# Attention decay as four extra rows of the score matmul, and the sigmoid taken from tanh

## The chip, the core and the metric

The kernel runs on one core of a Trainium2 chip. The metric is the device time of one launch in microseconds. A core has five engines with programs of their own: TensorE (PE, its weight loads shown as PEld), VectorE (DVE), ScalarE (ACT), GpSimd (POOL) and SyncE (SP), which here issues all transfers through its queue (SPq). Engines wait for each other by semaphores that the kernel sets by hand.

## The reference

Three layers follow each other: causal attention with a forget gate (4 batches of 8 heads, 576 positions, head size 64), a gated feed-forward layer (512 to 1536 to 512), and a layer of 8 experts (512 to 1024 to 512) whose mixing weights come from eight rounds of row and column normalization.

```
scores = q @ k.T / 8
cum    = cumsum(log(clip(f, 1e-4, 1)))            # one row of 576 for each head
scores = where(causal, -1e9, scores + cum[:, None] - cum[None, :])
attn   = exp(scores - max) ; attn /= attn.sum + 1e-9
x      = attn @ v                                  # 2304 tokens x 512
g, val = x @ w_gate, x @ w_val
x      = (g * 1/(1+exp(-g)) * val) @ w_out
P      = exp(x @ w_route - max), 8 rounds of row and column normalization
out    = sum over e of P[:, e] * (relu(x @ w1[e]) @ w2[e])
```

## The kernel before

All arithmetic keeps about fp32 precision: an operand is split into a high and a low part of type fp32r, and a product is made of the passes high x high, high x low and low x high. ACT writes the high part (a copy), DVE or POOL the low part (raw minus high).

**Attention, one head.** q and k are loaded twice over, into partitions 0 to 63 and 64 to 127 of `qk_raw` (L457). ACT writes their high parts (`qk_hi`, L660), DVE turns the second copy of k into its low part (`k_lo`, L805) and POOL writes q's low part (`q_lo`, L582). A score tile is then two matmuls over 128 rows (L1010): q high against k high and k low in one, q low against the same in the other. Work goes in four units, S0 to S3. For each unit POOL prepares a tile `decay` (L568): the negated sums of the head, loaded from DRAM into all 128 partitions (`neg_cum_rows`, L472), plus the row's own sum (`cum_col_head`, L561), times 8; a second instruction, an affine select (L576), writes the causal mask into its diagonal block. DVE adds `decay` to the scores in PSUM and takes the row maximum (`bias`, L774), ACT takes the exponentials and their sums (L646), DVE divides (`norm`, L784 to L792), PE transposes (T0 to T3, L1027), ACT and DVE split the result (L654, L798), and PE multiplies with v (P0, P1, L1049), from which ACT and DVE write x high and low (L671, L811).

**Gated layer.** In each of 12 steps for a batch, PE makes two gate products and two value products (items G and V, L981), ACT takes `sigmoid` of the gate product (L696), DVE multiplies it with the gate (L841) and with the value (L846) and splits the result (L852, L855), and PE multiplies with the output weights (items Y), which DVE adds up (L827, L830). The weights `g_raw` are loaded in pieces and split by ACT (L681) and POOL (L589).

**Order.** The order of items is written out by hand. Batch 0's attention runs alone (`ALONE_ORDER`, about 0 to 118 us), then in three stages the gated layer of one batch runs beside the attention of the next (`ORDERS`, `FIRST_ORDER`, about 118 to 640 us; the first two stages are two passes of one loop), then the gated layer of batch 3 alone, then the experts. Every engine walks the same list; the table `LAG` says how many items behind PE it does its own part. SP walks it too: at S0 of a head it issues the next head's q and k after `k_lo` and `q_lo` of this head, and a further head's negated sums; at T2 the next head's v, after `v_lo` (L612) of this head; weights at some G and Y items.

**Exponentials and sigmoids.** Exp and Sigmoid are in different tables of ACT. Where one follows the other, an `ACT_TABLE_LOAD` stands ahead of it; the rows of the profile put it on the line of the function that needs it (L646 or L696).

Of the kernel before, what the change touches and what calls it, by code (L numbers as in the profile page):

```python
# [53 lines left out]
MASKED = -1.0e9  # L54

# [17 lines left out]
CONSTANTS = 10  # L73
# [73 lines left out]
def tail():  # L147
# [12 lines left out]
       "silu": (1, 1), "value": (1, 1), "gated_lo": (2, 3), "x2_lo": (2, 3), "decay": (1, 1),  # L160
# [18 lines left out]
def build(nc, qk, v_main, v_tail, forget, w_gated, w_route, w_expert, out):  # L179
    with ExitStack() as ctx:  # L180
# [13 lines left out]
        NCB = [None, None]  # L194
        o = O_W
        DEC = at("decay", o, [PARTS, SCORES], F32); o += 4 * SCORES
# [3 lines left out]
        NCB[1] = at("neg_cum_rows1", o, [PARTS, SEQ], F32); o += 4 * SEQ  # L200
        VH = at("v_hi", o, [PARTS, NT, 3 * HD], F32R); o += 12 * NT * HD
        VL = at("v_lo", o, [PARTS, NT, 3 * HD], F32R); o += 12 * NT * HD
        QKS = at("qk_split", o, [PARTS, 3, SEQ], F32R); o += 12 * SEQ
# [12 lines left out]
        NCB[0] = at("neg_cum_rows0", o, [PARTS, SEQ], F32); o += 4 * SEQ  # L216
# [4 lines left out]
        ONES = at("ones_row", O_H + 8 * SEQ, [HEADS, SEQ], F32)  # L221
# [13 lines left out]
        CQ = at("cum_col", o, [PARTS, NT, HEADS], F32); o += 4 * NT * HEADS  # L235
        CQH = at("cum_col_head", o, [PARTS, 2, 8], F32); o += 64
# [11 lines left out]
        SIG = at("sigmoid", o, [PARTS, GF, GC], F32)  # L248
# [21 lines left out]
        nck_dram = nc.dram_tensor("neg_cum", [HEADS, SEQ], F32, kind="Internal").ap()  # L270
# [4 lines left out]
        s_cum = sem("cum_done"); s_nck = sem("neg_cum_done"); s_nckd = sem("neg_cum_in_dram")  # L275
        s_cqt = sem("cum_turned"); s_cq = sem("cum_col_done"); s_idz = sem("ident_zeroed"); s_seen = sem("wait_seen"); s_vz = sem("v_tail_zeroed")
        s_qk = sem("qk_loaded"); s_v = sem("v_loaded")
        s_nb = [sem("neg_cum_loaded0"), sem("neg_cum_loaded1")]
        s_qkhi = sem("qk_hi_done"); s_klo = sem("k_lo_done"); s_qlo = sem("q_lo_done")
        s_vhi = sem("v_hi_done"); s_vlo = sem("v_lo_done")  # L280
        s_cqh = sem("cum_col_picked"); s_dsum = sem("decay_summed"); s_dec = sem("decay_done")
# [9 lines left out]
        s_gp = sem("gate_product"); s_vp = sem("value_product"); s_sig = sem("sigmoid_done")  # L291
# [157 lines left out]
        def _(sp):  # L449
# [18 lines left out]
            def load_cum(i, j):  # L468

                h = heads(i, j, 1, 0)  # L470
                need(sp, s_dsum, heads(i, j, NU, -NU))
                sp.dma_start(NCB[j % 2][:], nck_dram[bass.ds(h, 1), :].to_broadcast([PARTS, SEQ]))\  # L472
                    .then_inc(s_nb[j % 2], 16)
# [11 lines left out]
            sp.wait_ge(s_nck, 1)  # L485
            sp.dma_start(nck_dram, FG[:]).then_inc(s_nckd, 16)
            sp.wait_ge(s_nckd, 16)
            load_cum(-1, 0)
            load_cum(-1, 1)

            def work(i, lag, kind, a, b):
                if lag:
                    return
                if first_batch(i) and (kind, b) == ("S", 1) and a < 3:

                    if a == 1:
                        load_gv(0)
                    if a == 2:
                        load_go(0)
                        sp.wait_ge(s_cqt, 1)  # L500
# [39 lines left out]
        def _(pool):  # L540
            pool.memset(IDN[:], 0.0).then_inc(s_idz, 1)
            pool.memset(ONE[:], 1.0).then_inc(s_const, 1)
            for t in (VH, VL):
                for c in (0, 2 * HD):
# [3 lines left out]
                               pattern=[[-1, PARTS]], channel_multiplier=1).then_inc(s_const, 1)  # L548
            pool.wait_ge(s_const, CONSTANTS)
# [3 lines left out]
            pool.wait_ge(s_cq, 1)  # L553

            def decay(i, j, u):

                par = j % 2
                need(pool, s_bias, heads(i, j, NU, u + 1 - NU))
                if u == 0:
                    settle(pool)  # L560
                    pool.tensor_copy(CQH[:, par, 0:NT], CQ[:, :, bass.ds(heads(i, j, 1, 0), 1)].rearrange(  # L561
                        "p t a -> p (t a)")).then_inc(s_cqh, 1)
                    pool.wait_ge(s_cqh, heads(i, j, 1, 1))
                    pool.wait_ge(s_nb[par], heads(i, j - par, 8, 16))
                settle(pool)
                for t in UNITS[u]:
                    r = ROWS[t]
                    last = pool.tensor_scalar(DEC[0:r, POS[t]:POS[t] + KEYS[t]], NCB[par][0:r, 0:KEYS[t]],  # L568
                                              CQH[0:r, par, t:t + 1], INV_SCALE, ALU.add, ALU.mult)
                last.then_inc(s_dsum, 1)  # L570
                pool.wait_ge(s_dsum, heads(i, j, NU, u + 1))
                settle(pool)
                for t in UNITS[u]:
                    r = ROWS[t]
                    diag = DEC[0:r, POS[t] + KEYS[t] - r:POS[t] + KEYS[t]]
                    last = pool.affine_select(out=diag, in_=diag, compare_op=ALU.is_ge, fill=INV_SCALE * MASKED,  # L576
                                              base=0, pattern=[[-1, r]], channel_multiplier=1)
                last.then_inc(s_dec, 1)

            def q_lo(i, j):  # L580
                pool.wait_ge(s_qkhi, heads(i, j, 1, 1))
                pool.tensor_tensor(QKS[:, 2, :], QKRAW[:, 0, :], QKS[:, 0, :].bitcast(F32), ALU.subtract)\  # L582
                    .then_inc(s_qlo, 1)
# [17 lines left out]
            for u in range(NU):  # L601
                decay(-1, 0, u)

            def work(i, lag, kind, a, b):
                if kind == "S" and head_exists(i, a + 1) and behind(i, lag, "decay"):
                    decay(i, a + 1, b)

# [25 lines left out]
        def _(act):  # L633
            act.wait_ge(s_clip, 1)
            act.activation(CUM[:], FG[:], ACT.Ln).then_inc(s_ln, 1)
            act.wait_ge(s_wr, 16)
# [20 lines left out]
            def qk_hi(i, j):  # L657
                act.wait_ge(s_qk, heads(i, j, 32, 32))
                need(act, s_score, heads(i, j, NU, 0))
                act.activation(QKS[:, 0:2, :], QKRAW[:], ACT.Copy).then_inc(s_qkhi, 1)  # L660

# [25 lines left out]
            def work(i, lag, kind, a, b):  # L687
# [58 lines left out]
        def _(dve):  # L746

            dve.memset(VRAW[TAIL:PARTS, FULL, :], 0.0).then_inc(s_vz, 1)
            dve.memset(ONES[:], 1.0).then_inc(s_const, 1)
            dve.memset(CQ[TAIL:PARTS, FULL, :], 0.0).then_inc(s_const, 1)  # L750
            for t in (PTH, PTL):
                dve.memset(t[TAIL:PARTS, PT_LEN - TAIL:PT_LEN].bitcast(F32), 0.0).then_inc(s_const, 1)
            dve.wait_ge(s_f, 16)
            dve.tensor_scalar(FG[:], FG[:], 1e-4, 1.0, ALU.max, ALU.min).then_inc(s_clip, 1)
            dve.wait_ge(s_ln, 1)
            dve.wait_ge(s_const, CONSTANTS)
            dve.tensor_tensor_scan(CUM[:], ONES[:], CUM[:], 0.0, ALU.mult, ALU.add).then_inc(s_cum, 1)
            dve.wait_ge(s_cum, 1)
            dve.tensor_scalar(FG[:], CUM[:], -1.0, None, ALU.mult).then_inc(s_nck, 1)

            dve.wait_ge(s_cqt, 1)
            dve.tensor_copy(CQ[:, 0:FULL, :], bank(0, FULL * HEADS).rearrange("p (t h) -> p t h", h=HEADS))
            dve.tensor_copy(CQ[0:TAIL, FULL, :], PS[0:TAIL, FULL * HEADS:NT * HEADS]).then_inc(s_cq, 1)

            def bias(i, j, u):
# [4 lines left out]
                dve.wait_ge(s_dec, heads(i, j, NU, u + 1))  # L770
                settle(dve)
                for t in UNITS[u]:
                    r, n = ROWS[t], KEYS[t]
                    last = dve.tensor_tensor_reduce(  # L774
                        out=PRB[0:r, POS[t]:POS[t] + n], in0=PS[0:r, score_at(i, j, t):score_at(i, j, t) + n],
                        in1=DEC[0:r, POS[t]:POS[t] + n], scale=-1.0 / INV_SCALE, scalar=3.0e38,
# [460 lines left out]
```

## Time and profile before

| | |
|---|---|
| time, median of 3 runs | 2366.37 us (2363.8 to 2369.8) |
| span of the profiled execution | 2368.0 us; the page gives no time around it |
| PE busy | 2293.5 us, 97% of the span |
| DVE, ACT, POOL busy | 1072.7, 736.8 and 584.4 us |
| chain that ended last, by engine | PE 87%, DVE 5%, issue 3%, ACT 2%, DMA 1%, POOL 1% |
| granted TensorE clock, mean | 0.990 |

The page's slices show two halves of different kind. Up to about 640 us DVE, ACT and POOL are each busy for half to nine tenths of a slice, beside PE; from there on PE is at nine tenths or more in every slice and the others at one to four tenths. In the second slice and the first the granted clock is at 7 and 9 tenths, later at 9 or 10.

### The profile page before, as it was taken

Reading aid. Unit: us, or ns where it says so; the run is one execution under the profiler, and the core shown is the slowest. Engines: PE = TensorE matmul, PEld = TensorE weight load, DVE = VectorE, ACT = ScalarE, POOL = GpSimd, SP = SyncE. Lnnn points to the kernel's source line nnn. Section 1 sums busy time; section 2 is a strip of 40 time slices with the busy share of each in tenths; the row PEclk is TensorE's granted clock in tenths of the full one; section 3 lists DMA queues with packets and bytes.
Section 4 is the critical chain, followed back from the end, with each engine's and each line's share of the span. In section 5 each row is a group of like instructions: output and inputs, shape, how many; then the busy total and the mean of one; then the engine's idle time right before and its main releaser. Section 6 shows DMA issues by size and latency. Waiting matters only on the chain.

```text
span 2368.0 us, 35578 instructions
## 1 busy us (share of the span) xinstructions
PE 2293.5 (97%) x13143; PEld 2124.8 (90%) x13143; DVE 1072.7 (45%) x2389; ACT 736.8 (31%) x1443; POOL 584.4 (25%) x637
## 2 busy tenths in 40 slices
PE   5799999999999999999999999999999999999999
PEld 4699999999999899999899989989989998999998
DVE  7889889889764353322222222222222222222222
ACT  5677778778521211111111111111111111111110
POOL 6666566666351101001010010100101010010100
PEclk9799999999999999999999999999999999999999
DMA  4333333333320010000101010010010001001001
GB/s 137 88 99 113 102 99 115 92 104 102 145 81 10 1 37 1 36 1 36 37 1 36 1 37 36 1 37 1 36 37 1 36 1 37 1 36 36 1 24 57
DMA packets 29120, 111.68 MB, mean 47 GB/s; under 512 B 6096, under 2 KB 10192, under 8 KB 23824
## 3 DMA queue, kind: packets, MB, share of 16 engines
q1 hardware_dynamic: 28944, 109.23, 14.7%
q8 instruction: 123, 2.02, 0.3%
q14 instruction: 53, 0.43, 0.1%
HBM read 104.42 MB, written 4.79 MB: 46 GB/s over the span
## 4 chain that ended last, share of the span: by engine, by line
PE 87%; DVE 5%; issue 3%; ACT 2%; DMA 1%; POOL 1%; DVEq 0%; SPq 0%; POOLq 0%; ACTq 0%
PE psum L981 84%; PE psum L1049 2%; PE psum L1027 1%; DMA qk_raw<-qk 1%; DVE gated_hi L852 1%; DVE probs L774 1%; DVE probs_t_lo L798 1%; DVE probs L792 0%; ACT probs L646 0%; DVE qk_split L805 0%; DVE gated_lo L855 0%; POOL decay L568 0%; DVE x L830 0%; DVE xl L811 0%; ACT L646 0%
## 5 line engine op out<-in xcount | busy, mean ns | idle before, releaser
L733 ACT ACTIVATE hidden_hi<-psum 128x384 fp32r<-128x384 f32 x384 | 189.0, 492 | 1329.4 <-PE psum L981 1329.3
L981 PE MATMUL psum<-xh,u_hi 128*128 128x384 f32 x1536 | 516.0, 336 | 14.0 <-issue 14.0
L981 PE MATMUL psum<-xh,u_lo 128*128 128x384 f32 x1536 | 515.5, 336 | 0.0
L981 PE MATMUL psum<-xl,u_hi 128*128 128x384 f32 x1536 | 515.0, 335 | 0.0
L923 DVE SCALAR_TENSOR_TENSOR hidden_lo<-psum,hidden_hi 128x384 fp32r<-128x384 f32 x384 | 214.1, 558 | 618.0 <-ACT hidden_hi L733 618.0
L597 POOL TENSOR_TENSOR u_lo<-u_raw,u_hi 128x1024 fp32r<-128x1024 f32 x64 | 153.6, 2400 | 1355.5 <-ACT u_hi L685 1347.9
L981 PE MATMUL psum<-u_hi,hidden_lo 128*128 128x512 f32 x1152 | 450.1, 391 | 0.0
L981 PE MATMUL psum<-u_lo,hidden_hi 128*128 128x512 f32 x1152 | 449.9, 390 | 0.0
L981 PE MATMUL psum<-u_hi,hidden_hi 128*128 128x512 f32 x1152 | 448.7, 390 | 0.0
L961 DVE SCALAR_TENSOR_TENSOR acc<-psum,route_p,acc 128x512 f32<-128x512 f32 x252 | 189.2, 751 | 480.3 <-PE psum L981 480.3
L981 PEld LDWEIGHTS psum<-xl,u_hi 128*128 128x128 f32 x1536 | 289.2, 188 | 17.7 <-issue 14.3
L981 PEld LDWEIGHTS psum<-xh,u_hi 128*128 128x128 f32 x1536 | 289.4, 188 | 4.7 <-issue 0.8
L981 PEld LDWEIGHTS psum<-xh,u_lo 128*128 128x128 f32 x1536 | 289.3, 188 | 0.0
L981 PEld LDWEIGHTS psum<-u_hi,hidden_lo 128*128 128x128 f32 x1152 | 216.2, 188 | 45.3
L981 PEld LDWEIGHTS psum<-u_lo,hidden_hi 128*128 128x128 f32 x1152 | 216.2, 188 | 43.1
L981 PEld LDWEIGHTS psum<-u_hi,hidden_hi 128*128 128x128 f32 x1152 | 216.3, 188 | 42.9
L981 PE MATMUL psum<-xh,g_hi 128*128 (+1 forms) x768 | 230.8, 301 | 5.5 <-DVE x L830 2.1
L981 PE MATMUL psum<-xh,g_lo 128*128 (+1 forms) x768 | 226.1, 294 | 0.0
L981 PE MATMUL psum<-xl,g_hi 128*128 (+1 forms) x768 | 226.1, 294 | 0.0
L589 POOL TENSOR_TENSOR g_lo<-g_raw,g_hi 128x512 fp32r<-128x512 f32 x144 | 192.5, 1349 | 90.2 <-ACT g_hi L681 89.9
L981 PEld LDWEIGHTS psum<-xh,g_hi 128*128 128x128 f32 x768 | 144.1, 188 | 8.2 <-issue 3.1
L981 PEld LDWEIGHTS psum<-xl,g_hi 128*128 128x128 f32 x768 | 144.2, 188 | 0.3
(102 smaller groups left out, 2925.5 us busy)
## 6 DMA issues: line engine op xcount, KB each, us to landing
u_raw<-w_expert SPq DMA_DIRECT2D x16, 2048.0 KB, 8.3
g_raw<-w_gated SPq DMA_DIRECT2D x24, 1024.0 KB, 5.2
qk_raw<-qk SPq DMA_DIRECT2D x64, 288.0 KB, 4.3
g_raw<-w_gated SPq DMA_DIRECT2D x24, 512.0 KB, 3.6
neg_cum_rows<-neg_cum SPq DMA_DIRECT2D x32, 288.0 KB, 4.5
out<-acc SPq DMA_DIRECT2D x18, 256.0 KB, 2.0
v_raw<-v_main SPq DMA_DIRECT2D x32, 128.0 KB, 2.1
v_raw<-v_tail SPq DMA_DIRECT2D x32, 16.0 KB, 2.1
```

Source lines behind the costliest of these rows:

```text
L589: pool.tensor_tensor(GLO[g % 2][:, w], GRAW[g % 2][:, w], GHI[g % 2][:, w].bitcast(F32), ALU.subtract).then_inc(s_glo, 1)
L597: pool.tensor_tensor(lo[:, k * n:k * n + n], raw[:, k * n:k * n + n], hi[:, k * n:k * n + n].bitcast(F32), ALU.subtract).then_inc(s_lo, 1)
L733: act.activation(HH[:, hb, f, :], bank(f, CH), ACT.Relu).then_inc(s_hh, 1)
L774: last = dve.tensor_tensor_reduce(out=PRB[0:r, POS[t]:POS[t] + n], in0=PS[0:r, score_at(i, j, t):score_at(i, j, t) + n], in1=DEC[0:r, POS[ ...
L798: last = dve.tensor_tensor(lo, src, hi.bitcast(F32), ALU.subtract)
L852: dve.tensor_copy(GHH[:, a % 2, b, :], HR[:, b, :]).then_inc(s_ghh, 1)
L923: dve.scalar_tensor_tensor(out=HL[:, hb, f, :], in0=bank(f, CH), scalar=0.0, in1=HH[:, hb, f, :].bitcast(F32), op0=ALU.max, op1=ALU.subtract)\
L961: dve.scalar_tensor_tensor(out=acc, in0=y, scalar=PM[:].rearrange("p e t -> p (e t)")[:, bass.ds(e * NTOK + TPC * c + t, 1)], in1=acc, op0 ...
L981: last = pe.matmul(out_ap, a, b, start=start and i == 0, stop=stop and i == len(passes) - 1)
L1027: last = pe.transpose(PS[0:n, off:off + r], PRB[0:r, POS[t] + a:POS[t] + a + n], IDN[0:r, 0:r])
L1049: last = pe.matmul(PS[:, at + q - q0:at + q1 - q0], v, p, start=x == 0, stop=x == len(passes) - 1, skip_group_check=True)
```

## The change

Two edits are made at once. Matmuls stay the same in number and shape.

**The decay** becomes part of the second score matmul. q low (64 rows) gets four more rows: 8 times the cumulative sum as high and low part, and two rows of ones; its partner, which was k high and k low, becomes k high (64 rows) with two rows of ones and the two negated parts; the other rows are zero. So the matmul adds 8 x (sum of the row minus sum of the column). The term q low x k low is no longer computed. What DVE adds is now one constant tile `causal_mask` of 128 x 640, made once. The buffers of q and k are doubled.

- At the start: sums are split and negated (ACT, DVE), written to DRAM in two transfers, and loaded back for each head as two transfers of 4 rows (`load_cum`). Five more memsets and the mask are new; the transposes of the sums on PE are gone.
- For each head: POOL's `decay` is gone altogether; `q_lo` handles 64 partitions. The load of 288 KB of negated sums is gone. New is a transfer from SBUF to SBUF that copies k high (64 x 576) beside the four rows (`copy_k`), issued by SP at S3 after `qk_hi` of the next head. PE's first score matmul of a head waits for it and for the four rows.

**The sigmoid** becomes (1 + tanh(g/2))/2: ACT takes Tanh with scale 0.5, and the two multiplications of DVE become scalar_tensor_tensor instructions, (tanh + 1) x gate and (0.5 x value) x that.

```diff
@@ SP @@
-                need(sp, s_dsum, heads(i, j, NU, -NU))
-                sp.dma_start(NCB[j % 2][:], nck_dram[bass.ds(h, 1), :].to_broadcast([PARTS, SEQ]))
+                need(sp, s_score, heads(i, j, NU, -NU))
+                for dst, rows in ((QK2, cumq_dram), (QK3, cumk_dram)):
+                    sp.dma_start(dst[par][HD:HD + 4, :].bitcast(F32), rows[bass.ds(h, 1)].rearrange(
+                        "a r s -> r (a s)")).then_inc(s_cr[par], 16)
+            def copy_k(i, j):
+                par = j % 2
+                sp.wait_ge(s_qkhi, heads(i, j, 1, 1))
+                sp.dma_start(QK3[par][0:HD, :].bitcast(F32), QK1[par][0:HD, 1, :].bitcast(F32))\
+                    .then_inc(s_kd[par], 16)
...
-            sp.wait_ge(s_nck, 1)
-            sp.dma_start(nck_dram, FG[:]).then_inc(s_nckd, 16)
-            sp.wait_ge(s_nckd, 16)
+            sp.wait_ge(s_cl, 1)
+            sp.dma_start(cumq_dram, CUMQ[:].bitcast(F32)).then_inc(s_cd, 16)
+            sp.wait_ge(s_cneg, 1)
+            sp.dma_start(cumk_dram, CUMK[:].bitcast(F32)).then_inc(s_cd, 16)
+            copy_k(-1, 0)
+            sp.wait_ge(s_cd, 32)
+            sp.wait_ge(s_const, CONSTANTS)
             load_cum(-1, 0)
-            load_cum(-1, 1)
...
-                    if head_exists(i, a + 2):
-                        load_cum(i, a + 2)
+                    if head_exists(i, a + 1):
+                        load_cum(i, a + 1)
+                if (kind, b) == ("S", 3) and head_exists(i, a + 1):
+                    copy_k(i, a + 1)
@@ ACT @@
+            act.wait_ge(s_cum, 1)
+            act.activation(CUMQ[:, 0, :], CUM[:], ACT.Copy, scale=INV_SCALE).then_inc(s_ch, 1)
...
-                    act.activation(SIG[:, b, :], bank(RING + 2 * b, GC), ACT.Sigmoid).then_inc(s_sig, 1)
+                    act.activation(SIG[:, b, :], bank(RING + 2 * b, GC), ACT.Tanh, scale=0.5).then_inc(s_sig, 1)
@@ DVE @@
+            dve.memset(CUMQ[:, 2:4, :].bitcast(F32), 1.0).then_inc(s_const, 1)
+            dve.memset(CUMK[:, 0:2, :].bitcast(F32), 1.0).then_inc(s_const, 1)
...
+            for t in QK2 + QK3:
+                dve.memset(t[HD:PARTS, :].bitcast(F32), 0.0).then_inc(s_const, 1)
...
-                        in1=DEC[0:r, POS[t]:POS[t] + n], scale=-1.0 / INV_SCALE, scalar=3.0e38,
+                        in1=MASK[0:r, m:m + n], scale=-1.0 / INV_SCALE, scalar=3.0e38,
...
-                    dve.tensor_tensor(HR[:, b, :], bank(RING + 2 * b, GC), SIG[:, b, :], ALU.mult)\
+                    dve.scalar_tensor_tensor(out=HR[:, b, :], in0=SIG[:, b, :], scalar=1.0,
+                                             in1=bank(RING + 2 * b, GC), op0=ALU.add, op1=ALU.mult)\
...
-                    dve.tensor_tensor(HR[:, b, :], bank(RING + 1 + 2 * b, GC), HR[:, b, :], ALU.mult)\
+                    dve.scalar_tensor_tensor(out=HR[:, b, :], in0=bank(RING + 1 + 2 * b, GC), scalar=0.5,
+                                             in1=HR[:, b, :], op0=ALU.mult, op1=ALU.mult).then_inc(s_hr, 1)
@@ PE @@
+                    pe.wait_ge(s_kd[par], heads(i, j - par, 8, 16))
+                    pe.wait_ge(s_cr[par], heads(i, j - par, 16, 32))
...
-                                     [(QKS[:, w, PARTS * t:PARTS * t + r], k) for w in (0, 2)], True, True)
+                                     [(QK1[par][:, 0, q], QK1[par][:, 1, a:a + n]),
+                                      (QK2[par][:, q], QK3[par][:, a:a + n])], True, True)
```

ACT's instructions near the head of the loop that holds the first two shared stages, before: between the sigmoids stand an exponential and two loads of a table.

```order
L652 REGISTER_ALU
L654 ACTIVATE probs_t_hi<-psum 128x3x128
L642 REGISTER_ALU
L646 ACT_TABLE_LOAD
L646 ACTIVATE probs,prob_sum<-probs,neg_max 64x576
L658 REGISTER_ALU
L660 ACTIVATE qk_split<-qk_raw 128x1152
L695 REGISTER_ALU
L696 ACT_TABLE_LOAD
L696 ACTIVATE sigmoid<-psum 128x288
```

The same place after the change:

```order
L645 REGISTER_ALU
L647 ACTIVATE probs_t_hi<-psum 128x3x128
L635 REGISTER_ALU
L639 ACTIVATE probs,prob_sum<-probs,neg_max 64x576
L651 REGISTER_ALU
L314 REGISTER_ALU
L653 ACTIVATE qk_split_60<-qk_raw 128x1152
L688 REGISTER_ALU
L689 ACTIVATE half_tanh<-psum 128x288
```

Both loads are gone; in ACT's whole list two are left, ahead of the first Ln and of the first Exp.

POOL in the attention of batch 0, from the end of head 1's decay, before: `q_lo` and `v_lo` stand between pieces of decay.

```order
L582 TENSOR_TENSOR qk_split<-qk_raw,qk_split 128x576
L568 TENSOR_SCALAR decay<-neg_cum_rows_57,cum_col_head 128x512
L576 AFFINE_SELECT decay<-decay 128x128
L612 TENSOR_TENSOR v_lo<-v_raw,v_hi 128x5x64
L568 TENSOR_SCALAR decay<-neg_cum_rows_57,cum_col_head 64x576
L576 AFFINE_SELECT decay<-decay 64x64
```

After, the same stretch and the head ahead of it (the numbers behind names tell two buffers of one kind apart):

```order
L571 TENSOR_TENSOR route_split<-route_raw,route_split 128x4x8
L578 TENSOR_TENSOR q_lo_cum_59<-qk_raw,qk_split_58 64x576
L578 TENSOR_TENSOR q_lo_cum_61<-qk_raw,qk_split_60 64x576
L603 TENSOR_TENSOR v_lo<-v_raw,v_hi 128x5x64
L578 TENSOR_TENSOR q_lo_cum_59<-qk_raw,qk_split_58 64x576
```

Nothing stands ahead of `q_lo` and `v_lo` any more but each other.

SP in the same stage, from the second load of q and k, before:

```order
L457 DMA qk_raw<-qk 64x1152 x2
L472 DMA neg_cum_rows_70<-neg_cum 128x576
L463 DMA v_raw<-v_main 128x256
L465 DMA v_raw<-v_tail 64x64
L457 DMA qk_raw<-qk 64x1152 x2
```

And after, with the numbers of the buffers, so that the two heads can be told apart:

```order
L460 DMA qk_raw_63<-qk 64x1152 x2
L476 DMA q_lo_cum1_61<-cum_q 4x576
L476 DMA k_hi_cum1_87<-cum_k 4x576
L483 DMA k_hi_cum1_87<-qk_split1_60 64x576
L466 DMA v_raw_98<-v_main 128x256
L468 DMA v_raw_98<-v_tail 64x64
L460 DMA qk_raw_63<-qk 64x1152 x2
```

One large transfer has become two small ones, and the copy of k high (L483) stands ahead of the load of v, where it waits for `qk_hi`.

## Rows read from the trace of the kernel before

**Rows 1.** Stretches in us: length, busy time of each engine (instructions), clock, DMA.
```profile
0.00:118.00 118.00, 78.23 (x416) 67.61 (x417) 91.06 (x284) 69.16 (x180) 77.40 (x143) 0.84 0.41 113
118.00:640.00 522.00, 506.09 (x3807) 494.28 (x3806) 451.54 (x1198) 388.38 (x759) 315.29 (x402) 1.00 0.36 108
640.00:2368.00 1728.00, 1709.13 (x8924) 1562.90 (x8922) 530.12 (x907) 279.23 (x507) 191.74 (x93) 1.00 0.07 24
```

**Rows 2.** Waits of PE, 118 to 640 us: total, times, longest.
```profile
PE psum L1027 <- DVE xl L811: 4.0, 5, 1.1
...
PE psum L981 <- POOL g_lo L589: 1.0, 1, 1.0
```

**Rows 3.** Groups by line: count, busy us, mean ns, idle before.
```profile
L646 ACT ACT_TABLE_LOAD x48 | 61.6, 1283 | 0.9
L696 ACT ACT_TABLE_LOAD x48 | 61.6, 1283 | 3.4 <-issue 2.5
...
L568 POOL TENSOR_SCALAR decay<-neg_cum_rows,cum_col_head 128x128 f32<-128x128 f32 (+4 forms) x160 | 97.0, 606 | 58.3 <-DVE neg_max L774 41.5 <-POOL cum_col_head L561 7.7 <-DMA neg_cum_rows<-neg_cum 0.6
```

**Rows 4.** Chain of waits: table loads, first and last of eleven (start, us).
```profile
138.08 1.28 ACT L696
...
602.78 1.28 ACT L646
```

**Rows 5.** Timeline of ACT near 485 us: start, us, instruction.
```profile
483.98 1.28 ACT L646 ACT_TABLE_LOAD   x1
485.27 0.62 ACT L646 ACTIVATE probs<-probs,neg_max 128x384 f32<-128x384 f32 x1
```

**Rows 6.** Timeline of the start: constants, sums, first scores, first bias.
```profile
1.10 0.54 DVE L749 MEMSET ones_row<- 32x576 f32 x1 [0.17 <-issue]
...
3.94 1.35 DVE L757 TENSOR_TENSOR_SCAN cum<-ones_row,cum 32x576 f32<-32x576 f32 x1 [0.75 <-ACT cum L635]
...
10.43 2.92 PE L981 MATMUL psum<-qk_split 128*128 128x128 f32 x9 [4.35 <-POOL qk_split L582]
...
12.90 0.29 DVE L774 CUSTOM_DVE_ANT_0 probs<-psum,decay 128x128 f32<-128x128 f32 x1 [3.87 <-POOL decay L576]
```

**Rows 7.** Timeline: scores of head 1, `v_lo`, load of head 2.
```profile
23.46 2.72 PE L981 MATMUL psum<-qk_split 128*128 128x128 f32 x8 [0.69 <-DVE qk_split L805]
23.53 0.86 POOL L612 TENSOR_TENSOR v_lo<-v_raw,v_hi 128x320 fp32r<-128x320 f32 x1
...
25.37 1.18 SPq L457 DMA_DIRECT2D qk_raw<-qk  x2
```

**Rows 8.** Chain of waits, 60 to 118 us, one turn of a head's loop.
```profile
71.88 5.28 DMA qk_raw<-qk
...
77.18 1.17 ACT qk_split L660
...
82.77 2.46 PE psum L981 x8
```

**Rows 9.** Timeline of a head in the first shared stage.
```profile
189.57 0.34 SPq L476 DMA_DIRECT2D g_raw<-w_gated  x1
...
190.85 1.15 ACT L660 ACTIVATE qk_split<-qk_raw 128x1152 fp32r<-128x1152 f32 x1
...
195.56 0.62 PE L981 MATMUL psum<-qk_split 128*128 128x128 f32 x4
```

**Rows 10.** Transfers by line: count, KB each, median us to landing.
```profile
g_raw<-w_gated SPq DMA_DIRECT2D x24, 1024.0 KB, 5.2
qk_raw<-qk SPq DMA_DIRECT2D x64, 288.0 KB, 4.3
...
v_raw<-v_main SPq DMA_DIRECT2D x32, 128.0 KB, 2.1
```

**Rows 11.** Groups by line: DVE's two kinds of instruction on a product in PSUM.
```profile
L923 DVE SCALAR_TENSOR_TENSOR hidden_lo<-psum,hidden_hi 128x384 fp32r<-128x384 f32 x384 | 214.1, 558 | 618.0 <-ACT hidden_hi L733 618.0
...
L846 DVE TENSOR_TENSOR gated_raw<-psum,gated_raw 128x288 f32<-128x288 f32 x96 | 43.5, 453 | 16.5 <-PE psum L981 15.8
```

More of the change, by code:

```diff
@@ L54 @@
 MASKED = -1.0e9
+WIDE = 512 + PARTS
 CH = 384
@@ L72 @@
 UW = KT * UF * PARTS + UF * DM
-CONSTANTS = 10
+CONSTANTS = 15
 ESTEPS = NUNIT * NC
@@ L159 @@
        "turned_lo": (0, 1), "x_lo": (0, 1), "add": (0, 1), "norm": (2, 2), "k_lo": (3, 3),
-       "silu": (1, 1), "value": (1, 1), "gated_lo": (2, 3), "x2_lo": (2, 3), "decay": (1, 1),
+       "silu": (1, 1), "value": (1, 1), "gated_lo": (2, 3), "x2_lo": (2, 3),
        "q_lo": (0, 1), "v_lo": (0, 2), "g_lo": (1, 1)}
@@ L199, in build @@
         PTL = at("probs_t_lo", o, [PARTS, PT_LEN], F32R); o += 4 * PT_LEN
-        NCB[1] = at("neg_cum_rows1", o, [PARTS, SEQ], F32); o += 4 * SEQ
         VH = at("v_hi", o, [PARTS, NT, 3 * HD], F32R); o += 12 * NT * HD
         VL = at("v_lo", o, [PARTS, NT, 3 * HD], F32R); o += 12 * NT * HD
-        QKS = at("qk_split", o, [PARTS, 3, SEQ], F32R); o += 12 * SEQ
+        QK1, QK2, QK3 = [], [], []
+        for i in range(2):
+            QK1.append(at(f"qk_split{i}", o, [PARTS, 2, SEQ], F32R)); o += 8 * SEQ
+            QK2.append(at(f"q_lo_cum{i}", o, [PARTS, SEQ], F32R)); o += 4 * SEQ
+        QK3.append(at("k_hi_cum0", o, [PARTS, SEQ], F32R)); o += 4 * SEQ
         QKRAW = at("qk_raw", o, [PARTS, 2, SEQ], F32); o += 8 * SEQ
@@ L220, in build @@
         CUM = at("cum", O_H + 4 * SEQ, [HEADS, SEQ], F32)
-        ONES = at("ones_row", O_H + 8 * SEQ, [HEADS, SEQ], F32)
+        CUMQ = at("cum_q_rows", O_H + 8 * SEQ, [HEADS, 4, SEQ], F32R)
+        CUMK = at("cum_k_rows", O_H + 24 * SEQ, [HEADS, 4, SEQ], F32R)
         URAW, ULO, UHI = [], [], []
@@ L468, in load_cum @@
             def load_cum(i, j):
-                h = heads(i, j, 1, 0)
-                need(sp, s_dsum, heads(i, j, NU, -NU))
-                sp.dma_start(NCB[j % 2][:], nck_dram[bass.ds(h, 1), :].to_broadcast([PARTS, SEQ]))\
-                    .then_inc(s_nb[j % 2], 16)
+                h, par = heads(i, j, 1, 0), j % 2
+                need(sp, s_score, heads(i, j, NU, -NU))
[7 more added lines that the diff above has]
+                    .then_inc(s_kd[par], 16)
             def load_gv(g):
@@ L548, in _ @@
                                pattern=[[-1, PARTS]], channel_multiplier=1).then_inc(s_const, 1)
+            pool.memset(MASK[:], 0.0).then_inc(s_idz, 1)
+            pool.wait_ge(s_idz, 2)
+            diag = MASK[:, WIDE - PARTS:WIDE]
+            pool.affine_select(out=diag, in_=diag, compare_op=ALU.is_ge, fill=INV_SCALE * MASKED, base=0,
+                               pattern=[[-1, PARTS]], channel_multiplier=1).then_inc(s_const, 1)
             pool.wait_ge(s_const, CONSTANTS)
@@ L552, in _ @@
                                ALU.subtract).then_inc(s_rl, 1)
[L553 to L578, printed above, removed]
             def q_lo(i, j):
                 pool.wait_ge(s_qkhi, heads(i, j, 1, 1))
-                pool.tensor_tensor(QKS[:, 2, :], QKRAW[:, 0, :], QKS[:, 0, :].bitcast(F32), ALU.subtract)\
-                    .then_inc(s_qlo, 1)
+                par = j % 2
+                need(pool, s_score, heads(i, j, NU, -NU))
+                pool.tensor_tensor(QK2[par][0:HD, :], QKRAW[0:HD, 0, :], QK1[par][0:HD, 0, :].bitcast(F32),
+                                   ALU.subtract).then_inc(s_qlo, 1)
             def g_lo(i, g, piece):
@@ L600, in _ @@
             q_lo(-1, 0)
-            for u in range(NU):
-                decay(-1, 0, u)
             def work(i, lag, kind, a, b):
-                if kind == "S" and head_exists(i, a + 1) and behind(i, lag, "decay"):
-                    decay(i, a + 1, b)
                 if (kind, b) == ("S", 3) and head_exists(i, a + 1) and behind(i, lag, "q_lo"):
@@ L658, in qk_hi @@
                 act.wait_ge(s_qk, heads(i, j, 32, 32))
-                need(act, s_score, heads(i, j, NU, 0))
-                act.activation(QKS[:, 0:2, :], QKRAW[:], ACT.Copy).then_inc(s_qkhi, 1)
+                need(act, s_score, heads(i, j, NU, -NU))
+                act.activation(QK1[j % 2][:], QKRAW[:], ACT.Copy).then_inc(s_qkhi, 1)
             def v_hi(i, j):
@@ L769, in bias @@
                 dve.wait_ge(s_score, heads(i, j, NU, u + 1))
-                dve.wait_ge(s_dec, heads(i, j, NU, u + 1))
                 settle(dve)
@@ L985, in _ @@
             pe.wait_ge(s_const, CONSTANTS)
-            pe.wait_ge(s_cum, 1)
-            for t in range(NT):
-                last = pe.transpose(PS[0:ROWS[t], HEADS * t:HEADS * t + HEADS],
-                                    CUM[:, PARTS * t:PARTS * t + ROWS[t]], IDN[0:HEADS, 0:HEADS])
-            last.then_inc(s_cqt, 1)
-            pe.wait_ge(s_cq, 1)
             def scores(i, j, u):
+                par = j % 2
                 if u == 0:
```

49 lines of the change are left out of this document (24 added, 25 removed).

## The prediction, made before the changed kernel ran

> **What bounds the kernel now.** I read the busy times by stretch first, to see in which part of the program anything can be won [rows 1]. From 640 us on, PE is busy for 1709.1 of 1728.0 us, and nothing that the change touches runs there (the tail of the gated layer and the experts); the change must earn its gain in the first 640 us. Those are two stages of different kind. In the stage alone (118 us) PE is busy for 78.2 us only, at a granted clock of 0.84, so 39.8 us of it are waits. In the three shared stages (522 us) PE is busy for 506.1 us at full clock: 15.9 us of idle time are all that faster helpers can give back there. DVE is busy for 451.5 of these 522 us, ACT for 388.4, POOL for 315.3, so DVE is the helper nearest to being a bound itself.
>
> The waits of PE come second: what released it last [rows 2]. In the shared stages it is nearly always DVE, mostly x low (4.0 us in 5 waits, the longest 1.1), and POOL once (1.0 us). So neither ACT nor POOL holds PE directly, but through what DVE waits for. That is why I read the chain of waits third: on it stand eleven whole table loads, between 138 and 603 us [rows 4]. With 1.28 us each they are 14.1 us. They come in seven places, one to three close together.
>
> **The change part by part.** The sum is made against the profiled execution. For it the page shows the span alone, 2368.0 us, and nothing around it; this is 1.6 us above the median of the runs and inside their spread.
>
> *Table loads, gone.* 48 + 48 loads of 1.283 us, 123.2 us of ACT [rows 3]; the new order of ACT has none between Tanh and Exp. What is off the chain earns nothing. Bounds: 0, if DVE's own queue is late in their place, to 14.1 us, the loads on the chain, which also nearly exhausts PE's 15.9 us. At each of the seven places PE's wait at the end is what can be won, and the one that repeats most is 1.1 us at the longest [rows 2]. I take 7 x 1.1, rounded: -8 us.
>
> A load costs ACT its own duration and no more: one begins at 483.98, takes 1.28, and the exponential behind it starts at 485.27 [rows 5]. The Trainium skill says otherwise ("ScalarE: Activation LUTs", section "What ACT_TABLE_LOAD costs"): to the 1283 ns, which these rows confirm, it adds about 1380 ns for a drain, about 2.66 us for each switch. By that, an estimate from that page, eleven switches would weigh 29 us, more than PE's idle time, and this term would be its cap, -15.9 us. No such gap stands in the trace, so the term stays.
>
> *Tanh for Sigmoid, and DVE's two multiplications.* The ACTIVATE keeps its shape. 192 tensor_tensor instructions of 453 ns turn into scalar_tensor_tensor [rows 11]. The nearest row of that kind is 558 ns for 384 columns; scaled to 288 columns it is 419 ns. So they lie between 419 and 558 ns, from -7 to +20 us of DVE, spread over all four gated stages and mostly beside PE's own work. I take 0.
>
> *Decay on POOL, gone.* The sums alone are 97.0 us [rows 3], the selects beside them shorter. On PE's side POOL's share in the shared stages is 1.0 us [rows 2]. Against that, DVE loses time where POOL works at the same moment; most of it meets the weights' low parts, which stay. Bounds 0 to 3 us; I take -1.5.
>
> In the stage alone POOL's queue matters more. The scores of head 1 start at 23.46, right after `k_lo`, which with `q_lo` is all that the next load of q and k needs. But SP stands before the load of v, which waits for `v_lo`; that ends at 24.39, late behind pieces of decay, and the load of q and k is issued only at 25.37 [rows 7]: 1.9 us lost. The loop of a head is load (5.28), `qk_hi` (1.17), the rest of the head to the next scores (82.77 less 78.35 is 4.4) and so on [rows 8]; a later load is a later head. For the seven heads after this one I count 0.3 us each for shorter queues. Together -4 us; bounds +2 (nothing won, and the additional issues of SP delay the load) to -10 (1.2 a head).
>
> *The start.* Constants come before the sums: two memsets of twice 576 columns in place of one of 0.54 us [rows 6], +1.6, though most of it passes while the forget gate is being loaded; four of 64 x 576, 4 x 0.54 = 2.2. The scan, 3.94 before, starts at about 6.2. Then a copy, a subtraction and a negation (2.3 together by estimate, three scans of 1.35 at most), two writes of 288 KB (3.4, between the 2.1 us of a v load and the 4.3 of a q, k load [rows 10]), 0.5 for issues and two loads of 4 rows (2.1, as the v load). First scores: 6.2 + 1.35 + 2.3 + 3.4 + 0.5 + 2.1 = 15.9, against 10.43. Before, the first bias stood still for decay until 12.90; now it follows its scores by about 1.5, at 17.4: +4.5. Of that 0.8 returns, since bias no longer waits for decay within the head. Together +3.7; bounds +1 to +6.
>
> *The copy of k high.* New on the way from `qk_hi` to the scores. In the stage alone it has 4.4 us (78.35 to 82.77 [rows 8]). In the shared stages, in the head shown, 3.56 us (192.00 to 195.56 [rows 9]). It moves 147 KB; a v load (128 KB) lands after 2.1 us, a load of 288 KB after 4.3 [rows 10]. At 2.2 it is hidden; `k_lo` and `q_lo` hide it, and if they were faster, the copy would be the last. At 4.3 it would cost 0.7 in each of 24 heads, 18 us. But a weight load of 1024 KB is issued at 189.57, lands after 5.2 us at 194.8 on the same queue, and the copy comes behind it, about when PE is ready. I take +1; bounds 0 to +18. Queued behind the copy on SP are v, which ACT takes only after the head's scores, and pieces of weights. The loads of sums shrink from 288 KB to 18 KB a head, which frees the queue.
>
> Sum: -8 - 1.5 - 4 + 3.7 + 1 = -8.8 us; 2368.0 becomes 2359.2, and with the 1.6 us to the median, 2357.6 us.
>
> **Rivals.**
> 1. *Everything returns.* All 15.9 us of the shared stages, a full us for each of 8 heads alone, the start at +2: 2366.4 - 15.9 - 8 + 2 = 2344. For it: eleven loads on the chain; doubled buffers of q and k, and idle ACT and POOL, so that bursts are caught up. Against it: most of PE's waits are single passes from PE over ACT and DVE back, which take their time on idle engines too.
> 2. *DVE takes the place.* It has work for 451.5 of 522 us [rows 1] and none of it goes. The loads then earn 2 us, the stage alone 2, the start takes 4: 2366. For it speaks that PE's waits name DVE; against it that DVE itself waited behind those loads on the chain.
> 3. *The copy is late.* It sits in the place of `q_lo` as the last thing that the scores wait for, behind weight loads on one queue. Its price is 0 up to 3.56 us behind `qk_hi` and 24 us for each us beyond; the change loses from 3.9 us on (8.8 / 24 = 0.37). At 4.3 it is +18 in place of +1: 2374.6, slower. For it: SBUF to SBUF is not in this trace, and 64 rows on one side; against it: the size, nearer to the v load.
>
> That Tanh would need a table of its own is excluded by the order of instructions.
>
> **How the numbers follow.** 0.3%, 7 us, is about what a measurement of this kernel tells from none: faster is below 2359.3, slower above 2373.5. Forecast 0.50, with a range of its own from 2353 to 2364; rival 1 0.17; rival 2 0.19; rival 3 0.14. Of the forecast's half 0.30 is below 2359.3, so faster is 0.30 + 0.17 = 0.47, same 0.20 + 0.19 + 0.01 = 0.40, slower 0.13. The range for 8 in 10 reaches from 2347 to 2371: it leaves out the far half of rival 1 and most of rival 3.
>
> **What would show it.** No table load between 118 and 640 us, and ACT's busy time in that stretch near 270 us; PE's busy time unchanged in the whole, its idle time in the stretch near 7 us in place of 15.9; POOL without decay; first scores near 16 us; the stage alone of unchanged length within a few us; transfers of the copy that land about 2.2 us after their issue. Wrong would be: waits of PE's weight loads or matmuls for the copy that sum to more than 5 us; first scores after 18 us; or scalar_tensor_tensor rows at 500 ns and more, with PE waiting for them.

## The result, and the profile after

| kernel | median, us | lowest to highest | ratio to before, 95% interval |
|---|---|---|---|
| before | 2366.53 | 2363.8 to 2369.8 (4 runs) | |
| changed | 2345.68 | 2344.66 to 2346.21 (4 runs) | 0.9905 (0.9892 to 0.9918) |

The changed kernel is faster by 20.9 us, where 8.8 were forecast, and lies below the range. Its profiled execution took 2343.6 us, 24.4 less than that of before. By stretch (columns as in [rows 1]):

```profile
0.00:118.00 118.00, 75.13 (x394) 64.68 (x395) 94.78 (x283) 68.31 (x178) 32.24 (x37) 0.84 0.39 103
118.00:640.00 522.00, 512.65 (x3863) 501.39 (x3863) 454.89 (x1212) 270.62 (x668) 214.31 (x160) 1.00 0.35 105
640.00:2343.60 1703.60, 1700.07 (x8885) 1555.11 (x8883) 523.20 (x899) 276.37 (x502) 187.63 (x90) 1.00 0.07 24
```

ACT and POOL lost what they should in the middle stretch, and PE's idle time there fell from 15.9 to 9.4 us. But in the last stretch, of which the forecast said that the change touches nothing there, it fell from 18.9 to 3.5 us. (The tail of the gated layer has the new multiplications too, but its length did not change.) Stage by stage, from the starts of the first matmuls in the traces (us; "shared" is the sum of the three shared stages, the tail of the gated layer takes 111.5 in every run):

| kernel | first scores | first gated product | shared | experts to the end |
|---|---|---|---|---|
| before | 10.4 | 115.5 | 512.8 | 1628.2 |
| changed | 15.8 | 117.5 | 505.7 | 1608.8 |
| difference | +5.4 | +2.0 | -7.2 | -19.4 |

So four fifths of the gain came in the experts. There PE's waits name it. Before, 640 us to the end (what released PE: total us, times, longest):

```profile
PE psum L981 <- issue: 14.0, 5, 3.3
PE psum L1159 <- DVE route_p L883: 1.6, 2, 1.4
```

After:

```profile
PE psum L1155 <- DVE route_p L882: 0.3, 1, 0.3
```

"Issue" is idle time for which the profile shows no releaser. The five waits stand at the five back jumps of the experts' loop. PE's timeline at the first of them, before (start, us, instruction):

```profile
1163.80 0.39 PE L981 MATMUL psum<-u_hi,hidden_lo 128*128 128x512 f32 x1
1166.64 0.33 PE L981 MATMUL psum<-xh,u_hi 128*128 128x384 f32 x1 [2.45 <-issue]
```

And after, where the next matmul follows after 0.23 us:

```profile
1156.97 0.39 PE L980 MATMUL psum<-u_hi,hidden_lo 128*128 128x512 f32 x1
1157.20 0.33 PE L980 MATMUL psum<-xh,u_hi 128*128 128x384 f32 x1
```

Behind two of these gaps the granted clock fell to half (1.2 of 2.4 GHz) for 3.4 us. Before, three stretches around the fourth gap (columns as in [rows 1]); the loss is about 1.7 us each time, an estimate from half of 3.4 us:

```profile
1770.00:1773.00 3.00, 1.55 (x9) 1.54 (x9) 0.00 (x0) 0.00 (x0) 0.00 (x0) 0.95 0.86 339
1773.00:1776.00 3.00, 3.00 (x11) 3.00 (x10) 0.56 (x1) 0.49 (x1) 0.00 (x0) 0.50 0.68 289
1776.00:1779.00 3.00, 3.00 (x19) 3.00 (x18) 0.56 (x1) 0.49 (x1) 0.00 (x0) 0.98 0.00 0
```

14.0 for the gaps, 3.4 for the clock and 1.3 for the shorter wait on DVE are 18.7 of the 19.4 us. The last of the three can't be put down to the change: two runs of one kernel (the version with both gains, below) have 1.6 us and 0.3 us for that wait. The page's queue of instruction transfers (packets, MB, share) also differs, by one packet of 16 KB for each of the five jumps. Before:

```profile
q8 instruction: 123, 2.02, 0.3%
```

After:

```profile
q8 instruction: 118, 1.93, 0.3%
```

The other rows that answer to the forecast, after. Table loads [rows 3] and DVE's two products [rows 11], by line:

```profile
L626 ACT ACT_TABLE_LOAD x1 | 1.3, 1283 | 0.7 <-PEq L1226 0.7
L639 ACT ACT_TABLE_LOAD x1 | 1.3, 1283 | 0.0
...
L845 DVE SCALAR_TENSOR_TENSOR gated_raw<-psum,gated_raw 128x288 f32<-128x288 f32 x96 | 43.6, 454 | 21.1 <-PE psum L980 20.4
L839 DVE SCALAR_TENSOR_TENSOR gated_raw<-half_tanh,psum 128x288 f32<-128x288 f32 x96 | 42.9, 447 | 27.6 <-ACT half_tanh L689 25.4 <-issue 1.8
```

First scores and first bias [rows 6], timeline:

```profile
15.80 0.44 PE L980 MATMUL psum<-qk_split 128*128 128x128 f32 x1 [15.80 <-DMA k_hi_cum<-cum_k]
...
17.20 0.29 DVE L772 CUSTOM_DVE_ANT_0 probs<-psum,causal_mask 128x128 f32<-128x128 f32 x1 [5.07 <-PE psum L980]
```

The copy of k high, transfers by line, 118 to 640 us (count, KB, median us to landing):

```profile
k_hi_cum<-qk_split SPq DMA_DIRECT2D x23, 144.0 KB, 2.3
```

### The profile page after: what moved, and what is told of

It is laid out like the page before. It is cut to its first block, busy times and chain, and to the rows that moved or that the text cites. A ratio compares the mean times of both kernels' runs of the same rounds, so it can differ in the third digit from the quotient of the medians.

```text
span 2343.6 us, 34757 instructions
## 1 busy us (share of the span) xinstructions
PE 2287.9 (98%) x13138; PEld 2121.2 (91%) x13138; DVE 1072.9 (46%) x2392; ACT 615.3 (26%) x1348; POOL 434.2 (19%) x287
## 4 chain that ended last, share of the span: by engine, by line
PE 91%; DVE 5%; issue 2%; ACT 1%; DMA 1%; DVEq 0%; POOL 0%; SPq 0%; ACTq 0%
PE psum L980 87%; PE psum L1045 2%; PE psum L1023 1%; DVE probs L772 1%; DVE probs L790 1%; DMA qk_raw<-qk 1%; DVE probs_t_lo L796 1%; DVE x L828 0%; DVE qk_split L803 0%; DVE xl L809 0%; ACT qk_split L653 0%; DVE prob_rec L785 0%; ACT probs L639 0%; DVE gated_hi L851 0%; DVE gated_lo L854 0%
```

## The experiments

Theory A: PE fetches its program in blocks of 16 KB, and the edits moved the loop's first instruction from the last places of a block to the first places of the next. Counted in the two programs, a matmul as two instructions, PE's part ahead of the loop is longer by 23 after the change. The Trainium skill ("Runtime: NRT & Kernel Launch", section "Instruction fetch mechanics") gives 256 instructions for such a block and says that a taken branch whose target isn't in the engine's window stalls until that block is fetched; the 16 KB agree with the packets above, the stall only in part, since the changed kernel jumps five times without one.

**Moving the loop and nothing else.** `settle(pe)` is one semaphore increment that nobody waits for. It is put ahead of PE's first wait, 23 times in the kernel before, 233 (256 less 23) and 193 times in the changed one:

```
+            for _ in range(23):
+                settle(pe)
             pe.wait_ge(s_const, CONSTANTS)
```

> The kernel before, with 23 semaphore increments at the start of PE's program, ahead of all its work; nothing else is changed. They move all later instructions of PE by 23 places, so that the loop of the experts starts where it starts in the changed kernel. Theory A (where the loop's first instructions lie in PE's 16 KB blocks of instructions decides): the five gaps of 2.6 to 3.7 us behind the loop's jumps are gone, and the experts take about 18 us less; about 2348 us. Rival B (the experts became faster by something that the two edits changed, such as traffic, ACT's or POOL's load, or the clock): no difference from before, 2364 to 2369 us, with the five gaps where they are.

> The changed kernel, with 233 semaphore increments at the start of PE's program, where PE waits for the first load anyway; nothing else is changed. 233 is 256 less 23, so the experts' loop starts at the same place in a block of 256 instructions as in the kernel before. Theory A: five gaps of 2.6 to 3.7 us come up behind the loop's jumps, and the experts are about 18 us longer; about 2364 us. Rival B: unchanged, 2344 to 2347 us (up to 3 us more if the start of PE is held up by the increments).

> The changed kernel with 193 increments at the start of PE's program in place of the 233 that brought back the five gaps of 2.5 to 2.9 us: the loop of the experts now starts 40 places farther from the end of a block of 256. Theory A, with these 40 places (about 20 matmuls of 384 columns, 3.3 us of PE's work) to bridge the time to the next block: gaps below 0.5 us or none. Rival (any start outside a block's first places costs the whole gap): five gaps of 2.5 us and more, as with 233.

| run | median, us | ratio | first scores | shared | experts |
|---|---|---|---|---|---|
| before + 23 | 2351.32 | 0.9924 (0.9907 to 0.9940) | 10.4 | 513.0 | 1610.7 |
| changed + 233 | 2380.5 | 1.0047 (1.0030 to 1.0064) | 36.9 | 505.4 | 1625.5 |
| changed + 193 | 2365.57 (one run) | | 30.5 | 509.6 | 1610.7 |

23 increments that do nothing took 17.5 us off the experts of the kernel before, and nothing else moved. In the changed kernel 233 brought the five waits back; PE's waits from 1000 us on:

```profile
PE psum L980 <- issue: 12.9, 5, 2.8
```

Its whole time missed the expectation by 16 us, because so many increments hold up the start (first scores at 36.9); the experts alone answer the question. With 193, 40 places farther from the block's end, there is no wait of PE in that stretch at all. So, as far as three places can show it, a jump costs something only where its target lies close before the end of a block. The profile of the changed kernel counts 123 packets of instructions again with 233, but with 193 too, so the additional packet is not itself the wait. By the starts of the packets in the traces, two follow each other at the first jump, whether PE waits or not: at 1161.07 and 1164.38 us in the kernel before, where the matmul that waited begins at 1166.64, and at 1174.23 and 1177.81 us with 193, where none waits. I read this as the block of the target and the one behind it: what is left of the first must keep PE busy until the second is there. Rival B is refuted.

**One edit at a time.** First the sigmoid's edit in the kernel before, then the decay's edit alone, as the changed kernel with `ACT.Sigmoid` and the two `tensor_tensor` put back. PE's program is that of the kernel before in the first, and that of the changed kernel in the second.

> The kernel before with the second edit alone: Tanh for Sigmoid, and the two scalar_tensor_tensor. PE's program is that of before, instruction for instruction. Theory A: the gaps in the experts stay, and only the shared stages gain, by the table loads, 5 to 8 us; about 2359 to 2361 us. Rival B, if what the sigmoid's edit changed gave the experts their gain: about 2340 to 2343 us. Rival C (DVE takes the place of the table loads): 2364 to 2367 us.

> The changed kernel with Sigmoid and the two tensor_tensor multiplications of before: the first edit alone. PE's program is that of the changed kernel, instruction for instruction. Theory A: the experts take 1608 to 1610 us as in the changed kernel, first scores at 16 us, first gated matmul near 117.5, the shared stages about as long as before (0 to 3 us less); about 2347 to 2351 us. Rival B, if the decay's edit gave the experts nothing: 2366 to 2370 us.

| run | median, us | ratio | first gated product | shared | experts |
|---|---|---|---|---|---|
| sigmoid alone | 2358.03 | 0.9954 (0.9937 to 0.9971) | 116.3 | 503.0 | 1625.5 |
| decay alone | 2364.75 | 0.9984 (0.9974 to 0.9993) | 118.2 | 525.2 | 1608.9 |

The sigmoid's edit earns 9.8 us in the shared stages, where 5 to 8 were expected. The decay's edit gets the experts' gain, as theory A has it, but makes the shared stages longer, by 12.4 us where the table loads stay and by 2.7 where they are gone (505.7 against 503.0). That was expected by no theory, and it is the forecast's term for POOL with the other sign.

**Both gains without the decay's edit**, and beside it the changed kernel on the same chip:

```
+            for _ in range(23):
+                settle(pe)
...
-                    act.activation(SIG[:, b, :], bank(RING + 2 * b, GC), ACT.Sigmoid).then_inc(s_sig, 1)
+                    act.activation(SIG[:, b, :], bank(RING + 2 * b, GC), ACT.Tanh, scale=0.5).then_inc(s_sig, 1)
```

> The kernel before with the sigmoid's edit alone and the 23 increments at the start of PE's program: the sum of two runs that each did one of these. If the two gains are independent (theory A), 10 + 17 us below before: 2338 to 2343 us, with shared stages of 169, 169 and 165 us, no gap behind the jumps of the experts' loop, and the experts at 1605 to 1608 us. Rival: PE's place in its instructions matters in the shared stages too, and the 23 places change these; then it lies above 2346 us.

> The sigmoid's edit with the 23 increments once more, on the same chip as the changed kernel: 2339 to 2343 us, 3 to 6 us below the changed kernel, since it keeps the decay's edit out, which costs 2 us until the first gated product and 2.7 us in the shared stages. Rival: the difference seen so far lay in the two chips or calls, and both are within 2 us.

> The changed kernel once more, for the comparison on one chip: 2344 to 2347 us.

The two gains add up: 2340.92 us, 0.9883 (0.9864 to 0.9902); and again 2338.96, 0.9883 (0.9868 to 0.9898), with the changed kernel at 2345.99, 0.9909 (0.9895 to 0.9922), on that chip. This version beats both kernels, the changed one by about 7 us in the medians. The two intervals still overlap by 0.0003, but the slowest of its five times, 2343.99, lies below the fastest of the changed kernel's five, 2345.32. In this pair the first gated product comes at 113.7 against 117.9 us, and the shared stages take 501.2 against 505.9; so the decay's edit costs 2.7 to 4.7 us there, by the run that one compares with.

**Why the decay's edit costs the shared stages.** Item by item, PE's starts of decay alone fall behind those of before at four places of a stage (us; in the first stage, by the times of before): +0.55 at 164.7, +0.89 at 196.4, +0.55 at 250.2 and +1.14 at 253.6. The second stage has all four again, the third all but the one at 250.2; together they are about 8.5 of the 12.4 us. Theory D blames POOL: its low parts of weights keep DVE waiting, and with the decay gone they start at other moments. Groups by line, 118 to 640 us, before (columns as in [rows 3]):

```profile
L792 DVE TENSOR_SCALAR probs<-probs,prob_rec 128x512 f32<-128x512 f32 (+4 forms) x117 | 53.5, 473 | 3.3
L852 DVE CAST gated_hi<-gated_raw 128x288 fp32r<-128x288 f32 x74 | 48.0, 649 | 0.3
```

After:

```profile
L790 DVE TENSOR_SCALAR probs<-probs,prob_rec 128x384 f32<-128x384 f32 (+4 forms) x118 | 68.1, 593 | 3.3
L851 DVE CAST gated_hi<-gated_raw 128x288 fp32r<-128x288 f32 x76 | 33.8, 445 | 0.3
```

What DVE no longer loses in one instruction it loses in another; whether PE waits for that is not in these sums. Two kernels change POOL's load alone. In one, the decay of the kernel before is cut to one column; in the other, decay alone gets the sums and selects back, into a tile that nothing reads:

```
-  last = pool.tensor_scalar(DEC[0:r, POS[t]:POS[t] + KEYS[t]], NCB[par][0:r, 0:KEYS[t]],
+  last = pool.tensor_scalar(DEC[0:r, POS[t]:POS[t] + 1], NCB[par][0:r, 0:1],
```
```
+  last = pool.tensor_scalar(IDLE[0:r, at:at + n], MASK[0:r, 0:n], ONE[0:r, 0:1], INV_SCALE, ALU.add, ALU.mult)
```

> The kernel before, with POOL's two decay instructions of every unit cut down to one column, so that scores get neither decay nor mask (the computation is changed by that); all waits, loads and the order stay. Theory D (POOL's low parts of weights and of q hold up DVE instructions that begin after them, and an emptier POOL only moves them onto others, on which PE waits): the shared stages become longer than before, by 3 to 9 us in sum, and the whole is 2366 to 2374 us, the stage alone being 2 to 4 us shorter. Rival, the forecast's term: less work on POOL is less held-up DVE time, shared stages 1 to 3 us shorter, the whole 2360 to 2364 us.

> The decay's edit alone, and beside it POOL does sums and selects of the old shapes and at the old places again, from the constant mask into a tile that nothing reads. Theory D: the shared stages, 525 us with the edit alone, go back towards the 513 of the kernel before: 513 to 519; the whole 2352 to 2360 us. Rival (the copy of k high, its place in SP's queue, or the new waits of PE make the shared stages longer): they stay at 522 to 528 us, or grow, and the whole stays at 2362 to 2370 us.

Measured: 2369.75 us, 1.0007 (0.9995 to 1.0019), shared 517.0; and 2360.96, 0.9971 (0.9961 to 0.9981), shared 521.6, where theory D expected 513 to 519. The first place comes with the empty POOL in all three stages (+0.53 to +0.57) and goes with the busy one: theory D, but only 1.6 of the 4.2 us by which the shared stages grew. The third is in neither and stays open. The second and the fourth are not there with the empty POOL, and stay with the busy one, at +0.75 and +0.59. So theory D is a part of it at most. Also, the stage alone did not become shorter with the empty POOL (first gated product at 117.8), which misses that expectation.

At the second place stands DVE's `gated_lo`, beside POOL's `q_lo`, which the edit cut from 128 partitions to 64. Timelines, before:

```profile
192.09 2.01 POOL L582 TENSOR_TENSOR qk_split<-qk_raw,qk_split 128x576 fp32r<-128x576 f32 x1 [1.75 <-ACT qk_split L660]
194.05 1.52 POOL L589 TENSOR_TENSOR g_lo<-g_raw,g_hi 128x512 fp32r<-128x512 f32 x1
...
193.20 1.21 DVE L855 TENSOR_TENSOR gated_lo<-gated_raw,gated_hi 128x288 fp32r<-128x288 f32 x1
```

After (the second row holds two `g_lo`, of which the first ends at 197.7):

```profile
194.50 1.94 POOL L578 TENSOR_TENSOR q_lo_cum<-qk_raw,qk_split 64x576 fp32r<-64x576 f32 x1 [4.39 <-ACT qk_split L653]
196.39 2.77 POOL L585 TENSOR_TENSOR g_lo<-g_raw,g_hi 128x512 fp32r<-128x512 f32 x2
...
195.54 2.47 DVE L854 TENSOR_TENSOR gated_lo<-gated_raw,gated_hi 128x288 fp32r<-128x288 f32 x1
```

Both begin about 1.1 us after `q_lo`. Before, `gated_lo` ends 0.3 us after `q_lo`; now it ends 0.3 us after the next instruction of POOL. The Trainium skill ("SBUF — State Buffer", section "Who interferes with whom") says that a DVE instruction with two inputs in SBUF contends with a POOL instruction that reads SBUF, for a pair of ports that one of them locks. That DVE is held beside `q_lo` agrees with it in both rows; that it is held for a second instruction of POOL, which began after it, the Trainium skill does not say. Two kernels test that. The kernel before gets the shape of 64 partitions (the other rows zeroed once), and the changed kernel a wait behind `q_lo`:

```
-  pool.tensor_tensor(QKS[:, 2, :], QKRAW[:, 0, :], QKS[:, 0, :].bitcast(F32), ALU.subtract)\
+  pool.tensor_tensor(QKS[0:HD, 2, :], QKRAW[0:HD, 0, :], QKS[0:HD, 0, :].bitcast(F32), ALU.subtract)\
```
```
                    ALU.subtract).then_inc(s_qlo, 1)
+  pool.wait_ge(s_qlo, heads(i, j, 1, 1))
```

> The kernel before, with POOL's low part of q over 64 partitions in place of 128; the other 64 rows are set to zero once, so q low x k low is left out, as in the changed kernel. Theory E (the 64-partition form of this instruction keeps DVE's gated_lo, which begins beside it, waiting until the next instruction of POOL has ended too): gated_lo instructions of 2.2 to 2.5 us beside q_lo turn up, as in the changed kernel, the P after it starts 0.7 to 0.9 us later in each of the three shared stages, and they grow by 2 to 5 us in sum: 2368 to 2373 us. Rival (the shape of q_lo is of no weight, and the order of POOL's neighbours or the time at which it starts decides): longest gated_lo stays at 1.5 us, and the time at 2364 to 2369 us.

> The changed kernel, with one wait more on POOL: behind q_lo it waits for the end of q_lo before it issues the next low part of weights. Theory F (DVE's gated_lo waits for a moment in which POOL holds nothing, and gets none where two of POOL's instructions follow each other without a break): gated_lo beside q_lo falls from 2.2 to 2.5 us to 1.0 to 1.3, the P after it comes 0.7 us earlier in each shared stage, 2341 to 2344 us. Rival (order of issue decides, not a break): unchanged, 2.2 to 2.5 us and 2344 to 2347 us.

The kernel before, with half the partitions in `q_lo`, is slower: 2374.15 us, 1.0029 (1.0019 to 1.0039), shared 520.8. Its `gated_lo` at the second place, and at the fourth, where it took 0.97 us before:

```profile
193.03 2.45 DVE L856 TENSOR_TENSOR gated_lo<-gated_raw,gated_hi 128x288 fp32r<-128x288 f32 x1
...
252.27 2.23 DVE L856 TENSOR_TENSOR gated_lo<-gated_raw,gated_hi 128x288 fp32r<-128x288 f32 x1
```

The second and fourth places are +0.76 and +0.60 in each stage, 4.1 of the 8.0 us, where 2 to 5 were expected in all; the rest lies mostly where one stage meets the next (there is one `gated_hi` of 2.76 us near the end of each of the first two stages). With the wait, the same moment of the changed kernel:

```profile
196.33 1.32 POOL L586 TENSOR_TENSOR g_lo<-g_raw,g_hi 128x512 fp32r<-128x512 f32 x1 [0.16 <-POOL q_lo_cum L578]
...
195.28 1.21 DVE L855 TENSOR_TENSOR gated_lo<-gated_raw,gated_hi 128x288 fp32r<-128x288 f32 x1
```

0.16 us of pause let `gated_lo` through, and the step of +0.73 is gone in all three stages (shared 502.7 against 505.7 and 505.9). So theories E and F hold for `gated_lo` and for the P behind it. In the changed kernel this one place is all or most of what the decay's edit costs in the shared stages: with the wait they are as short as with the sigmoid's edit alone (503.0). The longer `probs` cost nothing there, since they stay:

```profile
L791 DVE TENSOR_SCALAR probs<-probs,prob_rec 128x384 f32<-128x384 f32 (+4 forms) x118 | 69.2, 603 | 3.3
```

The time of the whole, 2345.1 us, 0.9903 (0.9886 to 0.9919), shows no gain and misses the 2341 to 2344 of theory F. In the profiled run the first gated product came at 119.0 for 117.5, and the experts took 1610.5 us for 1608.8, with the long wait on DVE for the mixing weights (`route_p`, 1.6 us). Whether the new wait of POOL holds up the stage alone, or this is chance, is open: in five runs of kernels whose stage alone is that of before, but for the 23 increments, the first gated product came between 113.7 and 116.3.

## Why the prediction was wrong

*The step that failed* is the first one: that from 640 us on nothing runs that the change touches, so that it must earn its gain ahead of that. 19.4 of the 24.4 us came from behind it, because the edit of PE's program ahead of the experts' loop moved that loop's first instruction. [Rows 1] show 18.9 us of idle PE in that stretch; I read the busy share (1709.1 of 1728.0) and not what the idle time was. One more view, PE's waits from 640 us on, would have shown 14.0 us with no releaser at loop jumps, which a change of PE's own program can move. That it would move them to the good side could be known only by counting instructions against blocks.

*Table loads* (-8): -9.8 with that edit alone. The mechanism was right: in that run PE's waits for x low (4.0 us) and for `gated_lo` (2.8 us) are gone, while those for `x` grew by 1.8. That the size came out near is in part luck, since it was seven times the longest of the repeated waits. ACT's busy time came to 270.6 for a forecast of 270, PE's idle time to 9.4 for 7.

*Tanh and the two multiplications* (0): right; 447 and 454 ns against 453 before, inside the bounds of 419 and 558.

*POOL's decay* (-1.5): wrong in sign. The term counted the work that leaves POOL, and left out the new shape of `q_lo`. In the shared stages the decay's edit costs 2.7 to 4.7 us beside the other edit: once in each stage a `gated_lo` is held beside the 64 partitions of `q_lo`, and P waits. PE's waits after, 118 to 640 us, have a group that before lacks, and that is gone with the pause behind `q_lo`. Without the other edit the cost is 12.4, of which 1.6 follow from the empty POOL (theory D); the rest is explained in part.

```profile
PE psum L1045 <- DVE probs_t_lo L796: 1.7, 3, 0.6
```

*Start and stage alone* (+3.7 - 4): first scores at 15.8 for 15.9, first bias at 17.2 for 17.4. What follows gave back 3.3 us where 5.8 were forecast, so that the first gated product came 2.0 us later in place of 0.3 earlier. Behind that, and so counted in the shared stages, the first twelve gated matmuls of this run took 1.36 us longer at half the clock (1.2 GHz), which the second run of the same kernel did not have. Stretches 115 to 120 us, before and after:

```profile
115.00:120.00 5.00, 4.50 (x34) 4.50 (x35) 3.07 (x12) 3.20 (x7) 1.00 (x2) 1.00 0.00 0
```

```profile
115.00:120.00 5.00, 4.67 (x19) 3.96 (x18) 2.25 (x8) 1.25 (x3) 0.00 (x0) 0.50 0.00 0
```

*The copy* (+1): 0 in waits of PE, which waits for no transfer after the first scores; landing 2.3 us for 2.2, for 144 KB as the page counts them (147 in the forecast). Rival 3 is refuted.

Ahead of the experts the sum is -5.1 for -8.8. *Rival 1* named 2344 us, near the result, but its 15.9 us from the shared stages never came: 9.4 us of idle time are still there. The number was met by another cause. *Rival 2* fails with the sigmoid's edit alone, which earned 9.8 us in the shared stages and not 2.

## What to carry to other kernels

Where an engine is idle at a loop's back jump and the profile names no releaser, shift its program by some instructions that do nothing before believing any other comparison: a change elsewhere can win or lose two to three us a jump, as here, only by moving the loop against the blocks in which instructions are fetched. Undo the parts of a change one by one: here one of two edits was a loss that a chance gain hid. Less work on POOL is not less waiting on DVE; look at which DVE instruction starts beside which POOL instruction.

## What the runs showed of the hardware that was not expected

- A back jump of PE cost 2.2 to 3.3 us of idle time where the loop's first instruction lay within 23 places of a block's end, and nothing 23 places later or 40 earlier.
- At two of the five gaps in the kernel before, and at one with the sigmoid's edit alone, 3.4 us at half the granted clock (1.2 GHz) came with the gap.
- 233 semaphore increments at the start of PE held up its first matmul until 36.9 us, 193 until 30.5.
- POOL's tensor_tensor on 64 partitions held DVE's `gated_lo` until the next POOL instruction had ended (2.45 us, and 2.2 at a second place), on 128 partitions only until its own end (1.21 us). Why the shape decides is open; a pause of 0.16 us behind it is enough to end it.
- What the fetches of the other engines cost at their own jumps was not tried.
